# Moving the low parts of the second tile's tokens from VectorE to GpSimd in the first tile of a mixture kernel

## The diff under test

In the first tile, GpSimd makes the three low parts of the second tile's tokens, at the end of its steps 11 to 13, behind its part of the gate. VectorE leaves them out in that tile only; for all later tiles it makes them as before. The semaphore `x_ready` counts them as before.

```diff
@@ gpsimd @@
                             pool.wait_ge(ghi_done, g + 1)
                             nc.gpsimd.tensor_tensor(g_lo[:, 1 - o, :], gate[:, 1 - o, :], g_hi[:, 1 - o, :].bitcast(F32),
                                                     ALU.subtract).then_inc(glo_done, 1)
+                        if i_is(i, 0) and FC1 - KC >= s > FC1 - 2 * KC:
+                            kc = s - (FC1 - 2 * KC + 1)
+                            pool.wait_ge(xhi_done, KC + kc + 1)
+                            nc.gpsimd.tensor_tensor(x[:, 1, LO, kc, :], x[:, 1, LO, kc, :].bitcast(F32),
+                                                    x[:, 1, HI, kc, :].bitcast(F32), ALU.subtract).then_inc(x_ready, 1)
@@ vector @@
-                        if FC1 - KC >= s > FC1 - 2 * KC and (not isinstance(i, int) or i < NT - 1):
+                        if FC1 - KC >= s > FC1 - 2 * KC and (not isinstance(i, int) or 0 < i < NT - 1):
                             x_lo(i + 1, s - (FC1 - 2 * KC + 1))
```

## The computation

```python
def _attn_ref(q, k, v, alpha):                 # 4 x 8 heads, 768 steps, 48 wide
    for t in range(S):
        state = alpha[:, :, t, :, None] * state + np.einsum('bhd,bhe->bhde', k[:, :, t], v[:, :, t])
        y[:, :, t] = np.einsum('bhd,bhde->bhe', q[:, :, t], state)
    return y

def _moe_ref(x, w_in, w_out, a, b):            # 384 -> 2048 -> 384
    h = x @ w_in
    P = a[0] + a[1] * h + a[2] * h**2 + a[3] * h**3
    Q = 1.0 + np.abs(b[0]) * np.abs(h) + np.abs(b[1]) * h**2
    return (P / (Q + 1e-06)) @ w_out

def _moe2_ref(x, w_in, w_out, g_ln):           # 384 -> 1024 -> 384
    h = x @ w_in
    e = np.exp(h - np.max(h, axis=-1, keepdims=True))
    solu = h * (e / (np.sum(e, axis=-1, keepdims=True) + 1e-09))
    mu = np.mean(solu, axis=-1, keepdims=True)
    var = np.mean((solu - mu) ** 2, axis=-1, keepdims=True)
    return ((solu - mu) / np.sqrt(var + 1e-06) * g_ln) @ w_out
```

## The kernel as it stood

| | us |
|---|---|
| median of 3 runs (788.01 to 793.51) | 788.58 |
| profiled execution, its own time | 791.46 |
| its span in the profile | 789.4 |
| TensorE, matmul, busy | 772.7 (98%) |
| VectorE busy | 688.0 (87%) |
| ScalarE busy | 563.3 (71%) |
| GpSimd busy | 309.2 (39%) |

### Profiler output for the unedited kernel

How to read it: one execution, slowest core, us unless ns; L and a number is a source line. 1 busy time by engine, 2 the same in 40 slices (tenths; PEclk the granted TensorE clock), 3 DMA queues, 4 the chain that set the end, 5 groups by cost and what they waited for, 6 DMA issues and landing times.

```text
span 789.4 us, 16107 instructions
## 1 busy us (share of the span) xinstructions
PE 772.7 (98%) x5403; PEld 723.4 (92%) x5403; DVE 688.0 (87%) x1252; ACT 563.3 (71%) x1139; POOL 309.2 (39%) x406
## 2 busy tenths in 40 slices
PE   8999999899999999999999999999999999999998
PEld 6788787798899999999999999999999999999988
DVE  7999999799998898889888988898889888988853
ACT  4555556588887786778777877787778777877643
POOL 5999998122223232323232323232323233323311
PEclk9999999899999999999999999999999999999999
DMA  9999998200100000000001000100010000000000
GB/s 213 230 261 250 249 256 222 61 1 1 31 1 1 23 29 11 1 28 23 10 0 37 13 10 0 40 10 10 1 39 10 10 8 2 11 11 12 1 20 31
DMA packets 93558, 42.96 MB, mean 54 GB/s; under 512 B 80648, under 2 KB 90448, under 8 KB 93520
## 3 DMA queue, kind: packets, MB, share of 16 engines
q1 hardware_dynamic: 88128, 28.77, 15.4%
q0 software_dynamic: 4592, 13.58, 5.9%
q10 hardware_dynamic: 800, 0.15, 0.1%
HBM read 33.04 MB, written 9.44 MB: 54 GB/s over the span
## 4 chain that ended last, share of the span: by engine, by line
PE 76%; DVE 15%; ACT 4%; issue 2%; DMA 1%; DVEq 0%; POOL 0%; SPq 0%; ACTq 0%; POOLq 0%
PE acc_ps L1223 22%; PE h_ps L1196 21%; PE y_ps L1179 12%; PE z_ps L1241 11%; DVE chunks_bp L553 3%; PE z_ps L1251 2%; DVE chunks_att L666 2%; PE chunks_y L427 2%; DVE work L1528 2%; DVE rec L1520 1%; PE chunks_ring L345 1%; DVE den L1516 1%; DVE chunks_rec L640 1%; DVE chunks_err L637 1%; ACT rec L1274 1%
## 5 line engine op out<-in xcount | busy, mean ns | idle before, releaser
L1402 POOL TENSOR_TENSOR g_lo<-work,g_hi 128x384 fp32r<-128x384 f32 x128 | 131.5, 1028 | 381.2 <-ACT g_hi L1346 380.6
L1196 PE MATMUL h_ps<-x,w 128*128 (+1 forms) x1134 | 223.0, 340 | 3.1 <-DVE work L1430 2.0
L1223 PE MATMUL acc_ps<-g_hi,w 128*128 128x384 f32 x768 | 218.3, 338 | 0.0
L1196 PEld LDWEIGHTS h_ps<-x,w 128*128 128x128 f32 x1134 | 199.0, 188 | 9.2 <-DVE work L1430 6.0
L1223 PEld LDWEIGHTS acc_ps<-g_hi,w 128*128 128x128 f32 x768 | 141.2, 188 | 0.3 <-POOL g_lo L1402 0.3
L1223 PE MATMUL acc_ps<-g_lo,w 128*128 128x384 f32 x384 | 129.6, 338 | 0.0
L1325 ACT ACTIVATE h<-h_ps 128x384 f32<-128x384 f32 x126 | 60.8, 482 | 91.3 <-PE h_ps L1196 91.3
L1423 DVE SCALAR_TENSOR_TENSOR den<-h,ncoef,den 128x384 f32<-128x384 f32 x128 | 78.5, 614 | 34.9 <-ACT den L1327 33.5
L1179 PE MATMUL y_ps<-w,lnT 128*128 128x384 f32 x528 | 100.0, 338 | 0.0
L1241 PE MATMUL z_ps<-w,x 128*128 128x512 f32 x396 | 99.1, 395 | 0.0
L1179 PEld LDWEIGHTS y_ps<-w,lnT 128*128 128x128 f32 x528 | 93.6, 188 | 1.9
(11 more groups left out here) (168 smaller groups left out, 1101.6 us busy)
## 6 DMA issues: line engine op xcount, KB each, us to landing
chunks_kin<-in_k_dram SPq DMA_DIRECT2D x32, 144.0 KB, 3.9
chunks_vin<-in_v_dram SPq DMA_DIRECT2D x16, 288.0 KB, 5.1
wstage<-in_moe_w_in_dram POOLq DMA_DIRECT2D x9, 512.0 KB, 5.1
attention_out<-solu SPq DMA_DIRECT2D x64, 72.0 KB, 2.7
out_dram<-ysb SPq DMA_DIRECT2D x24, 192.0 KB, 1.8
work<-in_alpha_dram SPq DMA_DIRECT2D x30, 144.0 KB, 4.3
chunks_qin<-in_q_dram POOLq DMA_DIRECT2D x28, 144.0 KB, 4.9
x<-attention_out SPq DMA_DIRECT2D x7, 576.0 KB, 3.8
```

The lines of the kernel that those rows point to most:

```text
L1196: mm = nc.tensor.matmul(h_ps[:, s % 2, 0:TT], w1[:, wz, kc, s * P:(s + 1) * P], xs[:, xz, kc, :], start=(n == 0), stop=(n == 3 * KC - 1))
L1223: mm = nc.tensor.matmul(acc_ps[:, dc, 0:TT], w2[:, wz, f, dc * P:(dc + 1) * P], rhs, start=(f == 0 and n == 0), stop=(f == FC1 - 1 and n = ...
L1402: nc.gpsimd.tensor_tensor(g_lo[:, 1 - o, :], gate[:, 1 - o, :], g_hi[:, 1 - o, :].bitcast(F32), ALU.subtract).then_inc(glo_done, 1)
```

## Timing with the edit

The edit hardly moved the run time (+0.25%).

The kernel became slower: 790.72 us (median of 22 runs, 789.04 to 795.17) against 788.68 us (22 runs, 787.76 to 793.51). The ratio is 1.0025, 95% interval 1.0013 to 1.0036, which is 1.0 to 2.8 us more.

The account below looks back on a forecast made before the run. VectorE was taken to bound the three low-part turns, then the 3.55 us ring: 11.68 - 3 x 3.55 = 1.03 us gained, no contention, so 788.58 - 1.03 = 787.55 us. Predicted 787.5 us, range 786.4 to 789.0.

Parts of the forecast that it names:

- Where the kernel is bound: Late first tile: VectorE is never free in the three low-part turns, 11.68 us together; each can shrink only to 3.55 us.
- the ring of ScalarE and VectorE operations from gate to gate: Late first tile: gate, high part, logarithm, exponential, two Newton steps, next gate; an ordinary turn of 3.55 us limits the gain.
- a shift there reaches the end: TensorE, fully busy for 30.00 us from 240 us, starts that stretch earlier; most of the 1.03 us should reach the end.
- What VectorE saves, 1.03 us: Three turns: VectorE loses three subtractions of 0.55 us, but the ring limits the gain to 1.03 us, not 1.65 us.
- GpSimd has room, and its part is ready in time: GpSimd, idle 2.88 us per step, fits three subtractions of about 1.01 us, ending near 197.9, about 2.9 us before TensorE's product.
- I expect no contention: Three turns: GpSimd's new subtractions should not slow VectorE, judged by one VectorE operation beside GpSimd; no cost was counted.
- The witness: VectorE's 0.61 us operation at 196.26, beside GpSimd's and no longer than elsewhere, cited as evidence against contention.
- The rival that the prediction named: GpSimd's new subtractions hold up VectorE's Newton steps entirely, costing 3 x 1.01 us against 1.03, ending at 790.6; no separate chance.

## Afterwards

### Why the prediction was wrong

The main cause: GpSimd's new subtraction, which reads two tensors from SBUF, held up the VectorE operation beside it, which takes both its inputs from SBUF too. That operation is the first Newton step, which corrects the reciprocal `rec` with the denominator `den`. Beside the three new subtractions it took 1.36, 1.36 and 1.35 us in place of 0.56 us, and each time it ended 0.42 us after GpSimd. A turn is the time from one gate to the next; the three turns in which the low parts are made took 13.03 us in place of 11.68. With `rec` moved to PSUM in those turns, and GpSimd subtracting at the same place, no Newton step took more than 0.56 us and the turns took 10.40 us. With the move to PSUM alone, and the low parts left to VectorE, they took 11.67 us. With GpSimd writing zeros for 0.96 us instead of subtracting, the step took 0.56 us and the turns 10.65 us.

- *Where the kernel is bound.* The prediction held that VectorE fills the three turns, that the ring of ScalarE and VectorE operations from gate to gate, 3.55 us, is the next limit, and that a shift there reaches the end. Right: without the hold-up three turns took 10.65 us, which is 3 x 3.55, and with it the turns lost 1.35 us and the stretch from the gate ahead of them to VectorE's last output operation 1.33 us.
- *What VectorE saves, 1.03 us.* Right as a term. With the low parts made by nobody, and GpSimd writing only, the turns took 10.65 us, which is 1.03 us less than 11.68, and the stretch to the end 1.07 us less.
- *GpSimd has room, and its part is ready in time.* Right. GpSimd was idle for 2.89 us in the row that the prediction cites for 2.88. Its new subtractions took 1.01 to 1.02 us, and the last ended at 197.83, 3.4 us ahead of TensorE's first product of the second tile at 201.25.
- *"I expect no contention."* This is the step that failed. The witness was VectorE's operation at 196.26, 0.61 us long beside GpSimd and elsewhere. It reads `work` from SBUF and `h_ps` from PSUM. The operations that the new subtraction came to lie on read `den` and `rec`, both from SBUF. The witness was of the wrong kind. So a term of 3 x 0.80 = 2.40 us was put at nothing: 2.40 less the 1.03 us saved is 1.37 us lost, and 1.35 us was measured.
- *The rival that the prediction named*, GpSimd's new subtractions holding the Newton steps up for their whole length, had the right mechanism and was a little too dear: 1.01 us for each turn, against 0.80 us (1.36 - 0.56). The step started 0.08 us after GpSimd and ended 0.42 us after it, and without GpSimd it takes 0.56 us. Net the turns lost 1.35 us and not 2.0 us. So the mechanism had been thought of and was discarded on one row. That the rival's 790.6 us lies close to the measured 790.72 us is luck: the trace shows 1.33 us of the difference, not 2.0.

The trace of before had a row that speaks against the forecast. VectorE makes the low parts of the first tile's own tokens by the same operation, and this is the view of its line (three instructions):

```profile
L613 DVE TENSOR_TENSOR x<-work,x x3: 544/547/2552, 136.5 to 139.4; 128x384 fp32r<-128x384 f32 x3
```

and the timeline of before around it:

```profile
136.23 2.36 POOL L969 TENSOR_TENSOR w<-wstage,w 128x1024 fp32r<-128x1024 f32 x1
136.46 3.49 DVE L613 TENSOR_TENSOR x<-work,x 128x384 fp32r<-128x384 f32 x3 [0.16 <-ACT x L540]
```

One of three equal instructions took 2.55 us in place of 0.55. It is the first, since the second starts only between 138.90 and 138.95 us. So it ran from 136.46 to 139.01 and ended 0.42 us after GpSimd's subtraction at 138.59: the same 0.42 us. Both its inputs are in SBUF, and GpSimd read two tensors from SBUF beside it.

This collision at the hand-over from the attention stands in four of the five profiles: one of the three instructions took 2.1 to 2.7 us, and TensorE was idle for 1.4 to 1.9 us until they were done. In the run in which GpSimd wrote zeros, VectorE happened to start them at 139.12 us, after GpSimd's subtraction had ended at 138.51. None was held, and TensorE did not wait for them:

```profile
L613 DVE TENSOR_TENSOR x<-work,x x3: 549/550/558, 139.1 to 140.1; 128x384 fp32r<-128x384 f32 x3
```

So the kernel before has a collision of the same kind and of about 2 us, which the change does not touch. What it costs to the end was not measured.

The Trainium skill, page "SBUF — State Buffer", section "Who interferes with whom", states this: a VectorE instruction with two SBUF inputs contends with a GpSimd instruction that reads SBUF, not with one that only writes it. All the runs here agree: 1.36 us against the reading one, 0.56 us against the writing one (0.96 us long), and 0.56 us with one input in PSUM.

The stretch from the gate to the last output, in one execution each, is 1.33 us longer. The medians differ by 2.04 us, with an interval of 1.0 to 2.8 us that holds the 1.33 us. The kernel before itself had a median of 788.68 us in one set of runs and 790.25 us in a later one, 1.57 us apart. What makes up the rest, if it is more than scatter, was not settled.

### What to carry to other kernels

Before moving work to GpSimd, list the VectorE instructions that it will lie on and where their inputs are. Here a GpSimd operation that reads SBUF cost nothing beside VectorE operations with at most one input in SBUF. In a turn of this kernel only two such operations follow each other, 0.55 and 0.61 us long, and GpSimd's subtraction for the gate, 1.01 us, lay there already. Where such a place is missing, a free PSUM tile for one operand can make it: here that turned 1.33 us lost into 1.28 us gained on the stretch from the gate to the last output, though the run times were too scattered to show the gain in the whole. And look at the longest duration of an instruction beside its median: here being held up was booked as busy time (547/551/1357 ns, shortest, median, longest) and appeared in no list of waits.

### What was not expected of the hardware

ScalarE was faster with the reciprocal in PSUM than in SBUF. In the three turns the exponential of 128x384 took 0.47 us from PSUM to PSUM against 0.52 us from SBUF to SBUF, and the logarithm 0.50 us from SBUF to PSUM against 0.53 us from SBUF to SBUF. The ring they lie on went from 3.55 us to 3.47 us a turn. The view of the exponential's line with the reciprocal in PSUM in those turns alone:

```profile
L1281 ACT ACTIVATE rec<-rec x125: 523/526/531, 148.1 to 747.4; 128x384 f32<-128x384 f32 x125
L1281 ACT ACTIVATE z_ps<-z_ps x3: 475/475/475, 188.8 to 195.7; 128x384 f32<-128x384 f32 x3
```
